# Transposes of a two-layer network kernel done by the two row halves of the TensorE array

**Trace summary.** How to read it: one execution, slowest core, us unless ns; L and a number is a source line. 1 busy time by engine, 2 the same in 40 slices (tenths; PEclk the granted TensorE clock), 3 DMA queues, 4 the chain that set the end, 5 groups by cost and what they waited for, 6 DMA issues and landing times.

```text
span 1231.5 us, 27202 instructions
## 1 busy us (share of the span) xinstructions
PE 1181.7 (96%) x9900; PEld 948.8 (77%) x9900; DVE 883.6 (72%) x1207; ACT 752.7 (61%) x1296; POOL 737.9 (60%) x546
## 2 busy tenths in 40 slices
PE   0888999999999999999999999999999999999998
PEld 0665778888887888888787887877788888787886
DVE  7769768587695858769586786858778685875442
ACT  1676565665656566566665656666665656656564
POOL 7686656556565655656565565655656565565654
PEclk9899999999999999999999999999999999999999
DMA  5221000000010000001000000000000000000000
GB/s 156 68 93 34 34 1 19 30 17 32 13 36 0 17 32 17 32 0 48 0 17 32 17 32 0 29 19 17 32 17 32 0 17 32 13 0 0 14 1 27
DMA packets 13879, 31.50 MB, mean 26 GB/s; under 512 B 1316, under 2 KB 7586, under 8 KB 13856
## 3 DMA queue, kind: packets, MB, share of 16 engines
q1 hardware_dynamic: 13856, 31.19, 7.7%
HBM read 24.89 MB, written 6.29 MB: 25 GB/s over the span
## 4 chain that ended last, share of the span: by engine, by line
PE 92%; DVE 4%; POOL 2%; ACT 1%; DMA 1%; issue 1%; SPq 0%; DVEq 0%; ACTq 0%
PE h L310 28%; PE acc_main L358 18%; PE h L326 15%; PE acc_tail L339 12%; PE acc_main L368 10%; PE acc_tail L348 6%; DVE tap L777 1%; DVE conv L757 1%; POOL g_lo L958 1%; PE acc_main L397 1%; PE acc_main L410 1%; DVE g_full L793 1%; DMA x_tile<-in_x 1%; DVE pre L784 0%; PE acc_tail L399 0%
## 5 line engine op out<-in xcount | busy, mean ns | idle before, releaser
L958 POOL TENSOR_TENSOR g_lo<-g_full,g_hi 128x512 fp32r<-128x512 f32 x511 | 692.4, 1355 | 478.7 <-ACT g_hi L557 477.0
L557 ACT ACTIVATE g_hi<-g_full 128x512 fp32r<-128x512 f32 x512 | 322.5, 630 | 128.9 <-PE acc_main L368 115.0
L784 DVE TENSOR_SCALAR pre<-h 128x512 f32<-128x512 f32 x240 | 165.6, 690 | 155.6 <-PE h L326 153.2
L797 DVE SCALAR_TENSOR_TENSOR g_full<-pre,h 128x512 f32<-128x512 f32 x256 | 174.1, 680 | 127.1 <-ACT pre L544 126.9
L541 ACT ACTIVATE pre<-pre 128x512 f32<-128x512 f32 x240 | 151.8, 633 | 180.9 <-DVE pre L784 178.9
L544 ACT ACTIVATE pre<-h 128x512 f32<-128x512 f32 x256 | 153.2, 598 | 114.5 <-PE h L326 109.1
L310 PE MATMUL h<-feed_hi,in_lo 64*128 64x512 f32 x512 | 206.3, 403 | 6.8 <-DVE g_full L793 3.5
L339 PE MATMUL acc_tail<-g_lo,out_tail 64*128 64x512 f32 x508 | 200.3, 394 | 7.0 <-POOL g_lo L958 7.0
L310 PE MATMUL h<-feed_tail,in_tail_hi 64*128 64x512 f32 x512 | 203.2, 397 | 1.6 <-ACT feed_again L571 1.5
L348 PE MATMUL acc_tail<-g_lo,out_tail 64*128 64x512 f32 x508 | 202.9, 399 | 0.0
L326 PE MATMUL h<-feed_tail,in_tail_hi 64*128 64x512 f32 x512 | 202.2, 395 | 0.0
(11 more groups left out here) (101 smaller groups left out, 3271.7 us busy)
## 6 DMA issues: line engine op xcount, KB each, us to landing
x_tile<-in_x SPq DMA_DIRECT2D x14, 960.0 KB
result<-o_tile SPq DMA_DIRECT2D x16, 384.0 KB, 2.3
stage_out<-in_moe_w_out SPq DMA_DIRECT2D x8, 384.0 KB, 4.9
stage_in<-in_moe_w_in SPq DMA_DIRECT2D x8, 256.0 KB, 3.2
stage_tail<-in_moe_w_in SPq DMA_DIRECT2D x16, 128.0 KB, 3.5
gen<-in_weight_gen SPq DMA_DIRECT2D x16, 112.0 KB, 2.2
x_tile<-in_x SPq DMA_DIRECT2D x1, 768.0 KB
x_tile<-in_x SPq DMA_DIRECT2D x2, 283.5 KB
```

What stands on the lines that cost most here:

```text
L557: nc.scalar.activation(g_hi[:, f % RING, :], g_full[:, f % RING, :], ACT.Copy).then_inc(hi_ready, 1)
L784: nc.vector.tensor_scalar(pre[:, f % RING, :], h_bank[f % RING][:, :], 0.0, None, ALU.min).then_inc(min_ready, 1)
L797: nc.vector.scalar_tensor_tensor(out=g_full[:, slot, :], in0=pre[:, slot, :], scalar=1.0, in1=h_bank[slot][:, :], op0=ALU.min, op1=ALU.mul ...
L958: nc.gpsimd.tensor_tensor(g_lo[:, slot, :], g_full[:, slot, :], g_hi[:, slot, :].bitcast(F32), ALU.subtract).then_inc(lo_ready, 1)
```

**Old kernel.**

| | before |
|---|---|
| median of 3 runs, us | 1234.71 (1233.63 to 1235.42) |
| profiled execution: own time, us | 1233.3 |
| profiled execution: span, us | 1231.5 |
| granted TensorE clock, mean | 0.995 |
| busy share PE / PEld / DVE / ACT / POOL | 96% / 77% / 72% / 61% / 60% |
| PE's share of the chain that ended last | 92% |

**Reference program.**

```python
# x: 2 x 4096 x 192, weight_gen: 2 x 4096 x 8 x 7; all float32
w = exp(weight_gen - max over the 7 taps); w = w / (sum over the taps + 1e-9)
out[b, s, h, :] = sum over k of w[b, s, h, k] * x_padded[b, s + k, h, :]      # 8 heads of 24
y = out.reshape(8192, 192)
h = y @ w_in                      # 192 -> 2048
y = where(h > 0, h, exp(min(h, 0)) - 1) @ w_out      # 2048 -> 192
h = y @ w_in2
z = (h * clip(h + 3, 0, 6) / 6) @ w_out2
```

**Patch.** The six transposes of a turn become twelve of 64 rows (64 tokens each). In the loop they come in two groups, the second half a cycle behind the first: in a group the lower half of the array turns three blocks into one bank of an accumulator pair while the upper half turns the other three into the other bank; in the second group they change places. `acc_main` and `acc_tail` become two banks of one tile, and the six blocks lie at columns 128 to 895, over both banks. The turn of x moves to the end of f = 10 and the middle of f = 12, that of z to the middle and the end of f = 8. ScalarE's order of copies out of the turned x is changed accordingly, and all of VectorE's now wait until the first three copies are done. The first and the last turn stay whole (`turn_whole`, six transposes), and VectorE takes one of the four main blocks of the last result.

```diff
-        acc_main = [psum(f"acc_main{i}", [P, cols]) for i in range(2)]
-        acc_tail = [psum(f"acc_tail{i}", [P, cols]) for i in range(2)]
+        acc = [psum(f"acc{i}", [P, 2 * cols]) for i in range(2)]
+        acc_main = [a[:, 0:cols] for a in acc]
+        acc_tail = [a[:, cols:2 * cols] for a in acc]
+        turned = [a[:, P:P + cols] for a in acc]
+        turned_tail = [a[:, P + cols:P + cols + cols // 2] for a in acc]
...
+            def turn_lower(block, j, side):
+                return nc.tensor.transpose(acc[side][:, (j + 1) * P:(j + 1) * P + tail], block(j)[lower, :],
+                                           identity[lower, 0:tail])
+
+            def turn_upper(block, j, side):
+                return nc.tensor.transpose(acc[side][:, (j + 1) * P + tail:(j + 2) * P], block(j)[upper, :],
+                                           identity[upper, tail:P])
+
+            def turn_begin(block, side):
+
+                for j in range(3):
+                    low = turn_lower(block, j, side)
+                    up = turn_upper(block, j + 3, side)
+                low.then_inc(turn_low, 1)
+                up.then_inc(turn_up, 1)
+
+            def turn_half_done(n):
+                pe.wait_ge(turn_up, n + 1)
+                pe.wait_ge(turn_low, n + 1)
+
+            def turn_end(block, side, done):
+
+                for j in range(3):
+                    low = turn_lower(block, j + 3, side)
+                    up = turn_upper(block, j, side)
+                low.then_inc(done, 1)
+                up.then_inc(done, 1)
...
                         else:
+                            if part == 4 and gate is not None:
+                                gate()
                             main_upper(s, g + 1, layer, acc, part - 2)
...
+                finish_pair(last_first, last_second, first, gate_mid)
+                if turn_mid is not None:
+                    turn_mid()
...
+                    if gate_end is not None:
+                        gate_end()
                     tail_upper(s, g + 1, layer_g, acc, 0)
+                if turn_last is not None:
+                    turn_last()
...
+            def x_ready_to_turn(t):
+                pe.wait_ge(att, (t + 1) * ATT_OPS)
+                if not (isinstance(t, int) and t == 1):
+                    pe.wait_ge(y_summed, t)
+
+            def z_ready_to_turn(t):
+                pe.wait_ge(z_copied, 2 * (t + 1))
+                pe.wait_ge(z_summed, 2 * (t + 1))
+
+            def x_turns(t, n):
+
+                return {10: (None, None, lambda: x_ready_to_turn(t), lambda: turn_begin(x_block, 0)),
+                        12: (lambda: turn_half_done(n), lambda: turn_end(x_block, 0, x_turned), None, None)}.get
+
+            def z_turns(t, n):
+
+                return {8: (lambda: z_ready_to_turn(t), lambda: turn_begin(z_block, 1),
+                            lambda: turn_half_done(n), lambda: turn_end(z_block, 1, z_turned))}.get
...
                 if f == 12:
-                    round_x(1, 0, 0, 0)
-                    round_x(1, 0, 0, 1)
+                    for part in range(3):
+                        round_x(1, 0, 0, part)
                 if f == 13:
-                    round_x(1, 0, 0, 2)
-                if f == 14:
                     round_x(1, 0, 0, 3)
...
-                dve.wait_ge(x_hi_ready, 4 * t + part + 1)
+                dve.wait_ge(x_hi_ready, 4 * t + 3)
...
-            dve.wait_ge(z_turned, tiles)
+            dve.wait_ge(z_turned, 2 * tiles)
             dve.wait_ge(o_stored, 16 * (tiles - 1))
+            nc.vector.tensor_copy(o_tile[:, 3, 0:P], turned[0][:, 3 * P:4 * P]).then_inc(o_ready, 1)
```

More of the change, by code:

```diff
@@ L64, in build_program @@
     groups = tile_rows * heads
+    blocks = tile_rows + tile_rows // 2
     assert RING == LAG and steps % 2 == 0
@@ L161, in build_program @@
         last_lo = sem("last_lo")
+        turn_low = sem("turn_low")
+        turn_up = sem("turn_up")
         low_even = sem("low_even")
@@ L207, in tap_shares, with tail_out @@
             return rows_k, by_tap(soft[:, :])[:, :, k:k + 1].to_broadcast([P, groups, group])
-        def tail_out(acc):
+        def tail_out(side):
             return (o_tile[:, :, P:d_model].rearrange("p (u c) d -> p c u d", c=2),
-                    acc_tail[acc][:, 0:cols // 2].rearrange("p (c u d) -> p c u d", c=2, u=2))
+                    turned_tail[side].rearrange("p (c u d) -> p c u d", c=2, u=2))
         def by_tap(ap):
@@ L283, in _ @@
             for t in range(tiles - 3, tiles):
-                sp.wait_ge(o_ready, 2 * (t + 1))
+                sp.wait_ge(o_ready, 2 * (t + 1) + (1 if t == tiles - 1 else 0))
                 sp.dma_start(out_rows[:, t * tile_rows:(t + 1) * tile_rows, :], o_tile[:, :, :]).then_inc(o_stored, 16)
@@ L390, in second_product @@
                     mm.then_inc(last_acc, 1)
[L392 to L414, removed]
@@ L416, in finish_pair, with x_block, z_block @@
-            def finish_pair(last_first, last_second, first=None):
+            def x_block(j):
+                return conv[:, j, 0:P] if j < tile_rows else conv_tail[:, 2 * (j - tile_rows):2 * (j - tile_rows) + 2,
+                                                                       :].rearrange("p u d -> p (u d)")
+            def z_block(j):
+                return z_main[:, j * P:(j + 1) * P] if j < tile_rows else z_tail[:, (j - tile_rows) * P:
+                                                                                 (j - tile_rows + 1) * P]
@@ new lines, in turn_whole @@
+            def turn_whole(block, side, done):
+                for j in range(blocks):
+                    last = nc.tensor.transpose(acc[side][:, (j + 1) * P:(j + 2) * P], block(j), identity[:, :])
+                last.then_inc(done, 2)
+            def turn_lower(block, j, side):
[4 more added lines that the diff above has]
+                                           identity[upper, tail:P])
@@ L418, in finish_pair @@
+            def finish_pair(last_first, last_second, first=None, gate=None):
                 c, f = (first[0], first[1]) if first is not None else (None, None)
@@ L437, in finish_pair, with two_steps @@
                         else:
+                            if part == 4 and gate is not None:
+                                gate()
                             main_upper(s, g + 1, layer, acc, part - 2)
-            def two_steps(first, second, last_first, last_second):
-                finish_pair(last_first, last_second, first)
+            def two_steps(first, second, last_first, last_second, turns):
+                gate_mid, turn_mid, gate_end, turn_last = turns if turns is not None else (None,) * 4
+                finish_pair(last_first, last_second, first, gate_mid)
+                if turn_mid is not None:
+                    turn_mid()
                 c, f, layer, feed, t = first
@@ L461, in two_steps, with phase @@
                     main_lower(s, g + 1, layer_g, acc, 2)
+                    if gate_end is not None:
+                        gate_end()
                     tail_upper(s, g + 1, layer_g, acc, 0)
-            def phase(c0, layer, t, feed, acc, before, after=None):
+                if turn_last is not None:
+                    turn_last()
+            def phase(c0, layer, t, feed, acc, before, turns_at=None):
                 for f in range(0, steps, 2):
@@ L484, in phase @@
                         last_first = None
-                    two_steps((c, f, layer, feed, t), second_at(LAG), last_first, second_at(LAG + 2))
-                    if after is not None:
-                        after(f)
+                    two_steps((c, f, layer, feed, t), second_at(LAG), last_first, second_at(LAG + 2),
+                              turns_at(f) if turns_at is not None else None)
+            def x_ready_to_turn(t):
[11 more added lines that the diff above has]
+                            lambda: turn_half_done(n), lambda: turn_end(z_block, 1, z_turned))}.get
             pe.wait_ge(id_ready, 1)
-            turn_x(0, 0)
-            phase(0, 0, 0, 1, 1, None, lambda f: turn_x(1, 0) if f == 12 else None)
+            pe.wait_ge(att, ATT_OPS)
+            turn_whole(x_block, 0, x_turned)
+            phase(0, 0, 0, 1, 1, None, x_turns(1, 0))
             phase(steps // 2, 0, 1, 0, 0, (0, 1, 0, 1))
@@ L497, in _ @@
                 c0 = steps + t * steps
[L499 to L509, removed]
+                phase(c0, 1, t, 1, 1, (0, 0, t + 1, 0), x_turns(t + 2, 2 * t + 1))
+                phase(c0 + steps // 2, 0, t + 2, 0, 0, (1, 1, t, 1), z_turns(t, 2 * t + 2))
             last_c = steps * (tiles - 1)
@@ L514, in _ @@
             phase(last_c + steps // 2, 1, tiles - 1, 0, 0, (1, 1, tiles - 2, 1),
-                  lambda f: turn_z(tiles - 2, 1) if f == 8 else None)
+                  z_turns(tiles - 2, 2 * (tiles - 2) + 1))
             end_c = last_c + steps
@@ L519, in _ @@
                 second_product(last_q + steps + f, f, 1, 0)
```

(33 more changed lines are left out.)

**Forecast.** The prediction took TensorE's own instruction stream as the limit. Thirty turns gaining 0.23 us each, 7 us in all, plus some 0.1 from the divided last copy, gave a likeliest time of 1227 us, range 1216 to 1237.

**After the run.** Run time went down by 1.6%.

| | before | after |
|---|---|---|
| median, us | 1234.27 (1233.63 to 1235.42, 4 runs) | 1214.68 (1213.31 to 1216.36, 4 runs) |
| span of the profiled execution, us | 1231.5 | 1212.9 |
| granted TensorE clock, mean | 0.995 | 0.994 |

The changed kernel is faster by 19.6 us: the ratio is 0.9841, its 95% interval 0.9824 to 0.9858.

A forecast was written before the change was run, and what follows sets the result against it.

The forecast's parts named there:

- PE's own stream is the limit: Between 400 and 900 us PE has no idle time to speak of; thirty turns at 1.01 us cost 30 us.
- No idle time to speak of: PE between 400 and 900 us: whatever a turn costs PE goes straight to the end.
- The first loads of a group of half transposes hide behind the pair before it: At each turn in the loop: the load port's 0.37 us idle before a turn's first load was expected to go.
- A pair of half transposes takes 0.10 us: At each split turn: three load-bound pairs, 0.30, plus about 0.09 for the next load; two groups make 0.78 us.
- The gain is 0.23 us per turn: At the thirty turns in the loop: 0.78 us in place of 1.01, a gain of 7 us in all.
- The turn of z, moved earlier: z gate moves some 2.3 us ahead, to about 400.7; the copy it waits for ends at 400.14, in time.
- The divided last copy: At the kernel's end: dividing the last copy adds some 0.1 us to the gain.
- The strongest way to slower: At both groups of each turn: switching between products and transposes costs, about 1.3 us per turn, 1244 us; chance of slower 0.15.

**Why the prediction was right on the direction and wrong on the size.**

The main cause of the 19.6 us is that turning with the two halves costs PE 0.48 us per turn where turning with the whole array cost 1.01, and there are thirty such turns. The run with whole transposes at the new places shows it: it differed from the changed kernel in the form of the transposes alone, and it took 1241.72 us against 1214.68. A second, smaller cause is an order of copies on ScalarE: alone, in the kernel before, it brought 1234.07 to 1228.16 us.

The prediction fell short in both: it put the turn by halves at 0.78 us instead of 0.48, 9 us in thirty turns, and gave the order of copies nothing. By its own sum, 1227 us, either miss alone would have left the time inside its range of 1216 to 1237, at 1218 or 1221 us; both together took it out.

- *PE's own stream is the limit, and a turn costs it 1.01 us, thirty times.* Right for the turns. "No idle time to speak of" was wrong: one cycle after the turns of x PE waited 0.28 us for `feed_again`, a second copy of a part of the turned x, which ScalarE made too late. The waits of PE hid it under the records' modelled length; the waits of the weight loads listed it, 13 times between 200 and 1220 us, and in the opening, at 81 us, once for 1.97 us. The change lets ScalarE make that copy a step earlier. With this order alone, the turns whole and in their old places, the wait was gone and the kernel 5.9 us faster (4.6 to 9.1). The prediction gave the new order no term.
- *The first loads of a group of half transposes hide behind the pair before it.* Right. In the changed kernel the first load of a group starts together with the last product of its half, and the first half transpose follows that product at the ordinary distance of 0.23 us; before, the load port stood idle for 0.37 us ahead of a turn's first load. The Trainium skill, TensorEngine Tiling (Array Packing), section Key Properties, says that a change of the tiling mode, and not of the tile alone, drains TensorE. The traces agree: going from halves to the whole array and back cost 0.35 us a time beyond the transposes themselves, going from products to half transposes and back about 0.05. (A turn in two groups of three whole transposes took 1.36 us, in one group of six 1.01; the difference is one more going over and back.)
- *A pair of half transposes takes 0.10 us, bound by loading, and leaves 0.09 of the next load in the open; a group of three pairs costs 0.39.* This is the step that failed, by its size: a group costs 0.24. With every half transpose issued twice the kernel took 10.25 us more for 180 pairs, 0.057 us each, or 0.063 by the starts in the trace, and only about 0.05 of a group is anything but its pairs. No run shows the 0.10: a load of a half transpose is recorded as 0.14 us long, but loads overlap with one another, and two of one half stood in 0.20 us, 0.06 apart. The spacing of the transposes went with their columns, 0.06 us at 64 and 0.11 at 128. Loading alone does not account for the 0.11, for two loads of the whole array were also seen 0.06 apart (448.87 and 448.93 in the run with whole transposes); whether the columns or the loads set the 0.06 stays open. Nor was it the length of the loads, for a load of a transpose is recorded as 140 ns long at 64 rows and at 128. The Trainium skill, TensorE: Matmul & The Clock Gate, section LDWEIGHTS (loading the stationary operand), says that a load's time goes by its columns and not by its rows. The traces of the transposes agree, with 140 ns at either number of rows; but the loads of products, of 128 columns as well, took 185 ns, so the columns are not all of it.
- *The gain is 0.23 us per turn, 7 in all.* It is 0.53 per turn by the costs above. Of it, 6 x (0.11 - 0.063) = 0.28 comes from the shorter stream, 0.35 - 2 x 0.05 = 0.25 from the changing over that is no longer paid. Thirty times 0.53 is 16 us, while between the kernel with the new copies alone (1228.16) and the changed one (1214.68) lie 13.5. The period of the loop bears out the smaller figure: a round, with one turn of x and one of z, took 72.66 us with the new copies alone (13 rounds from 182.93 to 1127.47) and 71.69 in the changed kernel (180.34 to 1112.27), which is 0.48 us per turn. Where the other 0.05 goes stays open.
- *The turn of z, moved earlier, has its input in time, but barely.* Right: in the changed kernel the copy it waits for ends at 395.09, its first half transpose starts at 395.51, and no wait of PE or of its weight loads is listed between 200 and 1200 us.
- *The divided last copy adds 0.1 us to the gain.* It adds nothing. From the start of the last product to the issue of the last store it is 3.6 us in both kernels (1225.21 to 1228.79, and 1206.64 to 1210.24): ScalarE is done sooner, but VectorE now has two copies, of 0.29 and 0.41 us, one after the other.
- *The strongest way to slower: changing over is paid at both groups, 1.3 us per turn, 1244 us.* This is what whole transposes at the two places did: 1.36 us per turn, 1241.72 us. With halves it does not happen, because what costs is the change of the array's division, not the change from products to transposes.

**What to carry to other kernels.**

In a stream of half-array products, give the small odd jobs the same division of the array: a whole-array instruction costs its own time and, here, another 0.35 us for going over and coming back, each time. Where PE looks busy without a gap, read the waits of the weight loads as well, for they show the short stops that the modelled length of products covers. And when a change comes with a reordering on another engine, give that its own term and, if possible, its own run; here it was worth 5.9 us alone, and the whole change 19.6.

**What the runs showed of the hardware that was not expected.**

- Weight loads recorded as 0.14 us long did not keep half transposes from following one another every 0.06 us on each half of the array (440.37, 440.43 and 440.49 on the lower one).
- PEld's busy time is a union of records. The changed kernel loads little more than before (the lengths of all loads add up to 1857 us, before to 1831), yet PEld went from 948.8 to 1090.0 us. Before, the two halves started their products together (447.89); in the changed kernel they ran 0.06 us out of step where the trace was read (440.14 and 440.20), so their loads no longer covered one another. With the half transposes issued twice the halves ran 0.02 apart and PEld showed 1035.5 us, at more instructions.
- The two halves are not held to one order. In the changed kernel the product of the lower half at 440.52 starts before the last half transpose of the upper one at 440.55, which stands ahead of it in the program.
